# An eight-expert greedy router: the last routing taken from what is left, router points moved by one product, early loads reordered

### What is the reference?

```python
N, D, E, F = (3072, 384, 8, 1024)          # tokens, width, experts, hidden width of one expert
# stage 1, for each of 4 x 8 heads over 768 steps:
state = f[:, :, t, :, None] * state + k_t (outer) v_t ;  y_t = q_t @ state
# stage 2, all 3072 tokens, hidden width 2048
h = x @ w_in ; g = relu(h) + log1p(exp(-abs(h))) ; x = g @ w_out
# stage 3
cap = N // E
logits = x @ w_gate
order = np.argsort(-logits.flatten())
for idx in order:
    tok, e = (int(idx) // E, int(idx) % E)
    if assigned[tok] >= 0 or counts[e] >= cap:
        continue
    assigned[tok] = e
    counts[e] += 1
for e in range(E):
    mask = assigned == e
    out[mask] = np.maximum(x[mask] @ w1[e], 0.0) @ w2[e]
```

### What does the change do?

It has three parts. The last routing (of expert number 7 in the order of filling) is `route_last`: the one expert not yet full is read off `pen`, its tokens are all that are not taken plus those assigned to it, and only two of the 14 points are left, `OWN` before entry 16 and `LIST` before entry 30. In the other routings ten of the points stand one entry later; points 0 to 3 stay. In the prologue SyncE issues `load_f(2)` ahead of `load_kq(1)` and the masks, ScalarE issues `wi0` after `Xc0`, `woT` is loaded as three pieces of a third each at three places, and `wo0` comes after `KV2`.

```diff
--- before.py
+++ after.py
@@ -76,8 +76,18 @@
     for n in range(KT if kind == "U" else ST)]
 
 
-POINT_AT = (53, 54, 11, 12, 16, 17, 22, 23, 27, 28, 33, 37, 40, 47)
-UPS_BEFORE_LIST = sum(m == ("U", m[1], KT - 1) for m in UP_DOWN[:POINT_AT[LIST]])
+POINT_AT = (53, 54, 11, 12, 17, 18, 23, 24, 28, 29, 34, 38, 41, 48)
+
+LAST_POINT_AT = {OWN: 16, LIST: 30}
+def ups_before_list(kn):
+
+    at = LAST_POINT_AT[LIST] if kn + 1 == E - 1 else POINT_AT[LIST]
+    return sum(m == ("U", m[1], KT - 1) for m in UP_DOWN[:at])
+
+
+def point_number(kn, j):
+
+    return kn * POINTS + (sorted(LAST_POINT_AT).index(j) if kn == E - 1 else j) + 1
 
 
 
@@ -107,8 +117,8 @@
 
 
 SCALAR_EARLY = order("""
-    log0 wi0 Xa0 Xb0 T0 log1 Xc0 Xa1 KV0 Xb1 log2 Xc1 woT0 Xa2 Y0 T1 KV1 Xb2 log3 Xc2 log4 wo0 T2 Xa3 Y1
-    KV2 Xb3 Xc3 Y2 X24 log5 T3 X34 KV3 X44 Y3 X25 X35""")
+    log0 Xa0 Xb0 T0 log1 Xc0 wi0 Xa1 KV0 Xb1 log2 Xc1 woT0 Xa2 Y0 T1 KV1 woT1 Xb2 log3 Xc2 log4 woT2 T2 Xa3
+    Y1 KV2 wo0 Xb3 Xc3 Y2 T3 X24 log5 KV3 X34 X44 Y3 X25 X35""")
 
 
 VECTOR_EARLY = order("""
@@ -511,13 +521,13 @@
             load_kq(0)
             load_f(1)
             load_v(0)
+            load_f(2)
             load_kq(1)
             for r in range(2):
                 sp_.dma_start(leafmask[64 * r:64 * r + CK, :],
                               cst[64 * r:64 * r + CK, P + 64 * r:P + 64 * r + CK]).then_inc(s_masks, 16)
                 sp_.dma_start(levmask[64 * r:64 * r + CK, :, :],
                               lmask[64 * r:64 * r + CK, :, HB * r:HB * r + HB]).then_inc(s_masks, 16)
-            load_f(2)
             load_v(1)
             load_kq(2)
             load_v(2)
@@ -888,7 +898,7 @@
                 elif name == "wi":
                     load_wi(nc.scalar, 0)
                 elif name == "woT":
-                    act.dma_start(woT, w_outT.rearrange("(k p) f -> p k f", p=P)).then_inc(s_woT, 16)
+                    act.dma_start(woT[:, u, :], w_outT.rearrange("(k p) f -> p k f", p=P)[:, u, :]).then_inc(s_woT, 16)
                 elif name == "wo":
                     load_wo(nc.scalar, 0)
                 elif name == "log":
@@ -917,7 +927,7 @@
 
             def list_out(kn, slot):
 
-                act.wait_ge(s_rp, kn * POINTS + LIST + 1)
+                act.wait_ge(s_rp, point_number(kn, LIST))
                 if not isinstance(kn, int) or kn:
                     act.wait_ge(s_stored, kn)
                 nc.scalar.activation(idx[:, slot, :], ring[:, 2, 288:288 + ST], ACT.Copy, bias=float(N // 2)).then_inc(s_list, 1)
@@ -934,11 +944,11 @@
                 if kn:
                     rows_of(kn - 1)
                 for ft in range(FT2):
-                    if kn < E - 1 and ft == UPS_BEFORE_LIST:
+                    if kn < E - 1 and ft == ups_before_list(kn):
                         list_out(kn + 1, (kn + 1) % 2)
                     act.wait_ge(s_mh, kn * FT2 + ft + 1)
                     nc.scalar.activation(hid[:, ft, :], h_ps[:, ft % 2, 0:CAP], ACT.Relu).then_inc(s_hr, 1)
-                if kn < E - 1 and UPS_BEFORE_LIST == FT2:
+                if kn < E - 1 and ups_before_list(kn) == FT2:
                     list_out(kn + 1, (kn + 1) % 2)
 
             list_out(0, 0)
@@ -1154,6 +1164,24 @@
             link(nc.vector.tensor_scalar(bits[:, 2:3], bits[:, 1:2], -1.0, float(254 << 23), ALU.mult, ALU.add))
             link(nc.vector.tensor_scalar(weff[:, :], top[:, :], big_all[:, 2:3], None, ALU.mult))
 
+            def list_of_own():
+
+                V = nc.vector
+                link(V.tensor_tensor(pos[:, :], ring[:, 2, 160:160 + NC], tie[:, :], ALU.mult))
+                link(V.tensor_scalar(high[:, :], pos[:, :], float(P), None, ALU.is_gt))
+                link(V.scalar_tensor_tensor(out=high[:, :], in0=pos[:, :], scalar=float(2 * P), in1=high[:, :],
+                                             op0=ALU.is_gt, op1=ALU.add))
+                link(V.scalar_tensor_tensor(out=low[:, :], in0=high[:, :], scalar=-float(P), in1=pos[:, :],
+                                             op0=ALU.mult, op1=ALU.add))
+                for m in range(ST):
+                    note(V.scalar_tensor_tensor(out=where[:, :, m], in0=high[:, :], scalar=float(m),
+                                                in1=tokno[:, :], op0=ALU.is_equal, op1=ALU.mult))
+                for c in range(NC):
+                    last = V.tensor_scalar(onelow[:, c, :], lowno_b[:, :], low[:, c:c + 1], None, ALU.is_equal)
+                    if c == NC // 2 - 1:
+                        last.then_inc(s_half, 1)
+                last.then_inc(s_rd, 1)
+
             def route(kn, slot):
 
 
@@ -1165,7 +1193,7 @@
                     ins.then_inc(s_rd, 1)
                     if (kn, point) == (0, 0):
                         note(nc.vector.tensor_scalar(key[:, :, :], logits[:, :, :], big_all[:, 2:3], None, ALU.mult))
-                    dve.wait_ge(s_rp, kn * POINTS + point + 1)
+                    dve.wait_ge(s_rp, point_number(kn, point))
 
                 V = nc.vector
 
@@ -1241,7 +1269,7 @@
                                             op0=ALU.mult, op1=ALU.add))
                 chain(V.scalar_tensor_tensor(out=pen[:, :], in0=es[:, :], scalar=-FAR, in1=pen[:, :],
                                              op0=ALU.mult, op1=ALU.add))
-                dve.wait_ge(s_rp, kn * POINTS + TIES + 1)
+                dve.wait_ge(s_rp, point_number(kn, TIES))
 
                 chain(V.scalar_tensor_tensor(out=sel[:, :], in0=ring[:, 2, 32:32 + NC], scalar=need[:, 0:1],
                                              in1=tie[:, :], op0=ALU.is_le, op1=ALU.mult))
@@ -1253,27 +1281,31 @@
                                      ALU.add).then_inc(s_rd, 1)
                 note(V.scalar_tensor_tensor(out=taken[:, :], in0=sel[:, :], scalar=FAR, in1=taken[:, :],
                                             op0=ALU.mult, op1=ALU.add))
-                dve.wait_ge(s_rp, kn * POINTS + OWN + 1)
-
-                chain(V.tensor_tensor(pos[:, :], ring[:, 2, 160:160 + NC], tie[:, :], ALU.mult))
-                chain(V.tensor_scalar(high[:, :], pos[:, :], float(P), None, ALU.is_gt))
-                chain(V.scalar_tensor_tensor(out=high[:, :], in0=pos[:, :], scalar=float(2 * P), in1=high[:, :],
-                                             op0=ALU.is_gt, op1=ALU.add))
-                chain(V.scalar_tensor_tensor(out=low[:, :], in0=high[:, :], scalar=-float(P), in1=pos[:, :],
-                                             op0=ALU.mult, op1=ALU.add))
-                for m in range(ST):
-                    note(V.scalar_tensor_tensor(out=where[:, :, m], in0=high[:, :], scalar=float(m),
-                                                in1=tokno[:, :], op0=ALU.is_equal, op1=ALU.mult))
-                for c in range(NC):
-                    last = V.tensor_scalar(onelow[:, c, :], lowno_b[:, :], low[:, c:c + 1], None, ALU.is_equal)
-                    if c == NC // 2 - 1:
-                        last.then_inc(s_half, 1)
-                last.then_inc(s_rd, 1)
+                dve.wait_ge(s_rp, point_number(kn, OWN))
+
+                list_of_own()
+
+            def route_last(kn, slot):
+
+                V = nc.vector
+                link(V.scalar_tensor_tensor(out=u8[:, :], in0=pen[:, :], scalar=0.0, in1=rev, op0=ALU.is_ge,
+                                            op1=ALU.mult))
+                link(V.tensor_reduce(full[:, :], u8[:, :], AX.X, ALU.max))
+                dve.wait_ge(s_y, kn)
+                V.tensor_scalar(widx[:, slot:slot + 1], full[:, :], -float(P), wrow, ALU.mult,
+                                ALU.add).then_inc(s_star, 1)
+                link(V.tensor_scalar(high[:, :], taken[:, :], 0.0, None, ALU.is_equal))
+                link(V.scalar_tensor_tensor(out=tie[:, :], in0=asg[:, :], scalar=full[:, 0:1], in1=high[:, :],
+                                            op0=ALU.is_equal, op1=ALU.max))
+                V.tensor_tensor_scan(run[:, 1:NC + 1], ones[:, 0:NC], tie[:, :], 0.0, ALU.mult,
+                                     ALU.add).then_inc(s_rd, 1)
+                dve.wait_ge(s_rp, point_number(kn, OWN))
+                list_of_own()
 
             route(0, 0)
-
-            for kn in range(1, E):
+            for kn in range(1, E - 1):
                 route(kn, kn % 2)
+            route_last(E - 1, (E - 1) % 2)
 
         @block.tensor
         def _(pe):
@@ -1435,7 +1467,7 @@
             def gate_product():
 
 
-                pe.wait_ge(s_woT, 32)
+                pe.wait_ge(s_woT, 16 * (KT + 1))
                 pe.wait_ge(s_exp, 7 * (PAIRS - 1) + 3)
                 wide = F1 // QUARTERS
                 for kk in range(KT):
@@ -1558,7 +1590,7 @@
             def point(kn, j):
 
                 if (kn, j) != (0, LIST):
-                    pe.wait_ge(s_rd, kn * POINTS + j + 1)
+                    pe.wait_ge(s_rd, point_number(kn, j))
                 if j < 2 * ROUNDS:
                     if j % 2 == 0:
 
@@ -1643,7 +1675,8 @@
```

(3 more changed lines are left out.)

### What does the profiler show before the change?

The page is one execution under the profiler, slowest core; times in us unless marked ns, Lnnn a source line. Parts: engine busy times, 40 slices in busy tenths (PEclk is TensorE's granted clock), DMA queues, the critical chain, the costliest instruction groups (busy, mean ns, idle before and its releaser), DMA issues.

```text
span 1030.4 us, 23297 instructions
## 1 busy us (share of the span) xinstructions
PE 981.4 (95%) x9422; PEld 593.6 (58%) x9422; DVE 542.5 (53%) x1442; ACT 456.6 (44%) x1078; POOL 290.4 (28%) x282
## 2 busy tenths in 40 slices
PE   6779999999999999999999999997999999999996
PEld 4646655565566566656556555554565565565553
DVE  5665454554454455445445422366756757757600
ACT  5556566657657666666666635401111111111120
POOL 1155223433343243343335300001113022122221
PEclk9789999999999999999999999998999999999998
DMA  6761211211211211211210000004314314223220
GB/s 185 218 194 32 58 32 46 65 31 39 73 31 36 70 36 31 63 50 30 61 51 14 30 13 24 1 16 154 131 40 161 130 48 153 110 76 146 82 111 24
DMA packets 51307, 74.47 MB, mean 72 GB/s; under 512 B 27008, under 2 KB 45568, under 8 KB 48768
## 3 DMA queue, kind: packets, MB, share of 16 engines
q1 hardware_dynamic: 43504, 31.98, 11.0%
q0 software_dynamic: 5376, 34.61, 9.2%
q10 hardware_dynamic: 2320, 6.40, 1.8%
HBM read 58.80 MB, written 9.44 MB: 66 GB/s over the span
## 4 chain that ended last, share of the span: by engine, by line
PE 86%; DVE 8%; issue 2%; DMA 2%; ACT 1%; SPq 1%; POOL 1%; DVEq 0%; POOLq 0%; ACTq 0%
PE banks L1465 24%; PE banks L1480 23%; PE banks L1613 10%; PE banks L1623 7%; PE banks L1392 3%; PE banks L1567 3%; PE banks L1512 3%; DVE work L1268 3%; PE banks L1412 2%; PE banks L1387 2%; PE banks L1429 2%; PE banks L1636 2%; PE banks L1370 1%; PE banks L1357 1%; PE banks L1602 1%
## 5 line engine op out<-in xcount | busy, mean ns | idle before, releaser
L1465 PE MATMUL banks<-xT,wi 128*128 128x384 f32 x768 | 274.1, 495 | 2.5 <-DVE g L1026 1.4
L1480 PE MATMUL banks<-wo,g 128*128 128x392 f32 x672 | 245.4, 501 | 0.0
L718 POOL TENSOR_TENSOR work<-work 128x384 f32<-128x384 f32 x112 | 131.8, 1198 | 246.3 <-ACT work L634 235.5
L1465 PEld LDWEIGHTS banks<-xT,wi 128*128 128x128 f32 x768 | 140.4, 190 | 96.4 <-DVE work L1026 5.9
L1480 PEld LDWEIGHTS banks<-wo,g 128*128 128x128 f32 x672 | 121.2, 190 | 74.0
L831 ACT ACTIVATE sp<-banks 128x384 f32<-128x384 f32 x128 | 62.7, 490 | 202.1 <-PE banks L1465 202.1
L1613 PE MATMUL banks<-work 128*128 128x384 f32 x384 | 144.6, 507 | 0.4 <-ACT work L933 0.2
L1026 DVE SCALAR_TENSOR_TENSOR g<-banks,sp 128x384 f32<-128x384 f32 x112 | 62.1, 554 | 144.9 <-ACT sp L835 144.9
L724 POOL TENSOR_TENSOR work<-work 128x384 f32<-128x384 f32 x84 | 84.6, 1021 | 126.1 <-ACT work L641 126.1
L1623 PE MATMUL banks<-work 128*128 128x384 f32 x336 | 118.3, 491 | 0.0
L940 ACT ACTIVATE work<-banks 128x384 f32<-128x384 f32 x64 | 31.4, 490 | 170.6 <-PE banks L1613 170.6
(11 more groups left out here) (172 smaller groups left out, 1020.3 us busy)
## 6 DMA issues: line engine op xcount, KB each, us to landing
work<-in_f SPq DMA_DIRECT2D x64, 72.0 KB, 2.1
work<-in_k SPq DMA_DIRECT2D x64, 72.0 KB, 2.0
work<-in_q SPq DMA_DIRECT2D x64, 72.0 KB, 2.0
work<-in_v SPq DMA_DIRECT2D x32, 144.0 KB, 2.2
x_rows<-x2s SPq DMA_DIRECT2D x7, 576.0 KB, 3.3
xT<-work SPq DMA_DIRECT2D x94, 36.0 KB, 1.9
work<-in_w_outT ACTq DMA_DIRECT2D x1, 3072.0 KB, 12.9
wi<-in_w_in ACTq DMA_DIRECT2D x1, 1536.0 KB, 8.7
```

The source lines that it names most:

```text
L718: ops.tensor_tensor(dst[rows, z, :], src[rows, s, :], expo[rows, (7 * u + e) % EXPO, :], ALU.mult).then_inc(done, 1)
L1465: last = nc.tensor.matmul(h_ps[:, n % 2, 0:TOK], wi[:, kk, ft * P:(ft + 1) * P], xT[:, t % 2, kk, :], start=(kk == 0), stop=(kk == KT - 1))
L1480: last = nc.tensor.matmul(x2_ps[:, m, 0:OW], g[:, n % 4, m * P:(m + 1) * P], wo[:, ft, :], start=(ft == 0), stop=(ft == FT - 1))
```

### How fast was the old version?

| | before |
|---|---|
| time, median of 3 runs | 1035.52 us (1034.26 to 1035.96) |
| the profiled execution's own time | 1032.23 us |
| its span | 1030.4 us |
| PE busy | 981.4 us, 95% |
| DVE busy | 542.5 us, 53% |
| ACT busy | 456.6 us, 44% |
| POOL busy | 290.4 us, 28% |
| chain that ended last | PE 86%, DVE 8%, issue 2%, DMA 2% |
| granted PE clock over the span | 0.98 |

### What was predicted before the run?

TensorE was taken to bound the routed part, busy almost without a gap from 745 to 988 us. Gains of 5.1 us (last routing), 0.5 us (moved points) and 2.7 us (prologue) made 8.3 us less: 1027.2 us, range 1024.0 to 1031.0.

### Did it help?

Faster: a run takes 0.66% less time than it did.

| | before | after |
|---|---|---|
| time, median | 1034.89 us (1034.23 to 1035.96, 4 runs) | 1027.93 us (1027.68 to 1029.12, 4 runs) |
| ratio to before | 1 | 0.9934, 95% interval 0.9917 to 0.9951 |
| profiled execution's own time, span | 1032.23 us, 1030.4 us | 1027.68 us, 1025.9 us |
| PE busy | 981.4 us, 95% | 974.5 us, 95% |
| DVE busy | 542.5 us | 521.8 us |

The kernel is 7.0 us faster. The same pair measured again later gave 1034.44 us and 1028.65 us, 5.8 us apart.

The account below looks back on a forecast made before the run.

Parts of the forecast that it names:

- one term that was too small: Last routing, beside the expert before the last: search work leaving TensorE's queue was to save 5.1 us, all on the chain.
- two that were too favourable: Ten routing points one entry later, counted as 0.5 us gained over six routings, and the reordered prologue loads, counted as 2.7 us.
- counting blocks: Last routing: five counting points of 24 short products go away, 0.76 to 0.92 us each, together about 4.1 us.
- other points: Last routing: five odd points, the sums, ties and the small waits before them go away, 0.5 us.
- the wait at the list: Last routing: TensorE's wait of about half a microsecond for 24 VectorE operations goes, with 14 entries between OWN and LIST.
- The moved points: Other six routings: the third counting point loses a 0.1 us wait and perhaps 0.16 us of overrun; 0.5 us gained in all.
- the next routing's first point: VectorE starts its list 0.73 us later, so its input's 0.72 us lead over TensorE at this point falls to nothing.
- The small gain of the moved counting points: Third counting point, one entry later: loses a wait of 0.1 us and perhaps the 0.16 us by which it runs long.
- The prologue: Start of the kernel: of TensorE's 3.9 us wait for unit 2's logits, 2.7 us were counted as kept to the prologue's end.
- the queries that were expected to come later: Prologue: unit 1's queries, for which VectorE waits until 15.19 us, are issued about 0.9 us later.
- arrive in time: Prologue: unit 2's logits, issued earlier and without the first weights beside them, no longer make TensorE stand 3.9 us.
- TensorE's queue, not VectorE's chain: Routed part: products taken from TensorE's queue come off the end; VectorE work counts only where TensorE stands still for it.

### Why the prediction came out near the time, and where its steps were wrong

The forecast was 1027.2 us (1024.0 to 1031.0), a gain of 8.3 us on the 1035.52 us of before; 1027.93 us was measured against 1034.89 us, a gain of 7.0 us, and 1028.65 us against 1034.44 us on repeating, 5.8 us. The total was close by luck: one term that was too small met two that were too favourable. Taken one by one, the parts gave 6.9 us, a loss of about 2 us and nothing, some 5 us in sum; the interval of the whole gain is 5.1 to 8.6 us in the first measurement, which begins just above that sum, and 3.9 to 8.1 us in the second, which holds it.

**Main cause of the result: the last routing without its search.** With this part alone the kernel took 1027.59 us against 1034.52 us, ratio 0.9929 (0.9914 to 0.9945). Those 6.9 us are the whole gain of the change. TensorE was busy in 37.95 of 38.87 us beside the expert before the last, so whatever leaves its queue there comes off the end. With five blocks of 24 unused short products put back into the changed kernel in the places of the counting points, it rose from 1028.65 to 1032.77 us, by 4.1 us. That is what the counting costs by holding TensorE; the rest is small points, waits for VectorE, and what each point does to the products behind it.

**The size of that term was too small.** The prediction summed 5.1 us: 4.1 us of counting blocks, 0.5 us of other points and 0.5 us of the wait at the list. With this part alone the trace gives 6.6 us (experts 5 and 6, from 39.74 and 38.87 us to 38.88 and 33.09 us). Beside the expert before the last, 3.3 us of the 5.8 us are the points' own instructions. The other 2.5 us lie in the experts' products, which are the same 96 matmuls before and after and take 33.7 us with the points between them and 31.2 us without. Of these, TensorE's standing at the list point makes up 0.8 us, not 0.5 us, that at the point of sums 0.3 us, and that at two of the counting points 0.25 us each. About 1.0 us is left for ten interruptions, and this was not in the sum: the two matmuls behind a block take 0.73 to 0.75 us where they take 0.65 us behind other products, and six matmuls behind a small point take 2.02 to 2.04 us instead of 1.94 us.

**The moved points: the sign was wrong.** Ten points one product later were counted as a gain of 0.5 us; they cost about 2 us. The step that failed was to follow only one consumer of the list's lateness, the next routing's first point, whose margin was read as 0.72 us and expected to fall to nothing. It fell below nothing: TensorE's block had started 0.56 us after its input, no counting block beside the experts starts sooner than 0.15 us after its input in these traces, and with the shift of 0.65 us it starts 0.24 us late. But that wait is covered by a longer one. The other consumer is the gather of the next expert's rows: ScalarE copies the list (0.18 us), GpSimd issues three gathers (0.94 us, then 1.84 us for the second, with 0.74 us and 0.30 us of issue ahead of them and 0.30 us ahead of the third), and the last one lands 3.00 us after it is issued. From the start of the list product to the next expert's transposes this is 8.2 us, and TensorE's own work in that stretch was also 8.2 us. A list one product later takes that product (0.65 to 0.75 us) out of the cover.

With the last routing and the loads as changed, and only the point that numbers the expert's own tokens (`OWN`) and the one that builds its list (`LIST`) moved, the kernel took 1031.12 us against 1027.24 us with no point moved, 3.9 us more. The traces give 0.64 to 0.71 us for each of experts 1 to 5; expert 0 has the same move beside it, but its stretch varies by 2 us between executions and shows nothing. `LIST` still waited for VectorE as before (3.1 us in both), since both points had moved together. The page "DMA: Bandwidth & Descriptors" of the Trainium skill, section "Anatomy of one DMA — SWDGE (gpsimd) path", gives a transfer from GpSimd a fixed cost of about 2.0 us plus its bytes at 436 GB/s, by which one gather of 192 KB would take an estimated 2.5 us; the 2.93 to 3.50 us in the trace of the changed kernel are longer and decide.

**The small gain of the moved counting points was seen rightly.** A wait of 0.08 us and an excess of 0.17 us go at one counting point per expert (0.92 us at entry 16, 0.75 us at entry 17), while the wait that the first counting point has in its place costs nothing beside the gather. By the times, the eight other moves return some 2 us of the 3.9 us (ratio 0.9962 with `OWN` and `LIST` alone, 0.9942 with all ten, measured at two times, the intervals overlapping); over experts 1 to 5 the traces show 1.0 and 1.5 us. All ten together cost about 2 us (0.9942 against 0.9923 with none; 1.8 and 2.4 us over experts 1 to 5 in the traces). As the intervals of the times overlap, that net size is less sure than the 3.9 us of the pair.

**The prologue: 2.7 us were counted, none can be measured.** Unit 2's logits did arrive in time, and the queries that were expected to come later came earlier (13.85 us instead of 15.19 us). What failed was "arrive in time" as the end of the argument: the same queue then delivered unit 3's logits in 7.00 us, beside the first weights, which are now issued at 12.26 us and not at 6.12 us, and TensorE stood 5.0 us for them where it had stood 3.9 us for unit 2. That the weights made them slow was not separated from the rest. With the new load order alone the kernel took 1034.52 us against 1034.52 us, ratio 0.9992 (0.9979 to 1.0006). The first profile of the changed kernel seemed to show a gain of 2.3 us (first hidden tile at 59.4 us instead of 61.7 us), of which 0.76 us were the gate's products at a higher granted clock. But five other executions with these loads start it at 61.6 to 62.7 us, and two with the old loads at 61.7 and 62.9 us.

**What was right and carried the forecast:** that TensorE's queue, not VectorE's chain, sets the price of a routing point beside the experts. VectorE's busy time shrank by 20.7 us (542.5 to 521.8 us), and the last routing, where that work went, gave only 6.6 us.

### What carries over to other kernels?

Where an in-order engine is busy all the time, price a removed instruction group by its time on that engine plus what it does to its neighbours, and find the rest in the waits it had caused. Before moving a producer later, list all its consumers, and for each compare the length of its chain with the work that covers it; a transfer that shows no wait may be covered by exactly as much work as it needs, and then a shift of one product costs one product. A load moved forward in a shared queue moves others back, so look for the next transfer that is waited for, and do not take a shorter prologue from one profile when the same code varies by as much.

### What did the runs show of the hardware?

- A pair of f32 matmuls of 384 columns took 0.65 us behind its like and 0.73 us behind a block of 24 bf16 products of 63 columns, also when the block's input was constant and nothing waited. Six such matmuls behind one or two small products took 2.02 to 2.04 us instead of 1.94 us. Why was not tried.
- The second of three gathers issued by GpSimd lasted 1.82 to 1.84 us in every stretch where a VectorE operation of 1.73 us (1512 elements per partition, f32 to bf16) ran across its start, beside expert 5 as well in the kernel before, and 0.95 us beside expert 5 in the kernels with the new last routing, where there was none. That the one caused the other was not tried.
- The granted clock in the prologue differs between executions. From 56 to 63 us it was 0.64 of full speed in before and 0.86 in after, where the 24 products of the gate took medians of 1061 and 810 ns; their durations lie between 592 ns and 1062 ns, about a factor of two as between the levels of 2.4 and 1.2 GHz. In the 6 us ahead of that stretch TensorE was busy for 2.42 us in before and 3.16 us in after, at a granted 0.50 in both.
